# Expert slots: a third buffer for the half of layer one's rows that is turned by DMA, one instruction for each parting and joining, and another order of ScalarE's and GpSimd's work

## The diff under test

It touches the slots from 6 on. The buffers of half 0 (`h0_bufs`) become three; the third is the last of the three buffers of gathered rows, which then alternate between two. With that, the transposing DMA of slot n waits for the low part of slot n - 2 and no longer for that of n - 1, nor for its high part. Each parting into 16-bit planes and each joining, two instructions before, is one of the same elements. ScalarE takes the preceding slot's result (`finish(n - 1)`) before it joins half 0, and GpSimd reads the slot's ids (`find`) before the scatter, gathers after it, and makes half 0's low part after both.

```diff
--- before.py
+++ after.py
@@ -295,11 +295,15 @@
         hs = g_full[:, :, :].rearrange("p a n -> p (a n)")
         yb = y[:, 0:2, :]
         ht = y[:, 2:4, :].rearrange("p a (b n) -> p (a b) n", n=P)
-        h0_bufs = (hs[:, 0:512], ht[:, 0:HALF, :].rearrange("p b n -> p (b n)"))
+        h0_bufs = (hs[:, 0:512], ht[:, 0:HALF, :].rearrange("p b n -> p (b n)"), xg[:, AHEAD - 1, :])
 
         def ht_part(n, h, part):
 
             return ht_parts[n % 2][part][:, h * HALF:(h + 1) * HALF, :]
+
+        def rows_of(n):
+
+            return xg[:, n % AHEAD if n < BY_DMA else n % (AHEAD - 1), :]
 
         def by_pe(n, h):
 
@@ -316,7 +320,7 @@
         def hidden_read(n, h):
 
             if n >= BY_DMA and h == 0:
-                return h0_parted, 2 * (n - BY_DMA + 1)
+                return h0_parted, n - BY_DMA + 1
             return hr_copied, by_pe(n, h)
 
         stage2 = emb[:, :, :].rearrange("p e n -> p (e n)")
@@ -899,7 +903,7 @@
                     pe.wait_ge(x_done, STEPS)
                     pe.wait_ge(turned_copied, STEPS)
                 for k in range(DC):
-                    mm = pe.transpose(x_ps[:, k, :], xg[:, n % AHEAD, k * P:(k + 1) * P], c["ident"][:, :])
+                    mm = pe.transpose(x_ps[:, k, :], rows_of(n)[:, k * P:(k + 1) * P], c["ident"][:, :])
                 mm.then_inc(x_turned, 1)
 
             def look_up(n):
@@ -1542,9 +1546,9 @@
             def turn_rows(n):
 
                 m = n - BY_DMA
-                act.wait_ge(parted, 2 * (m + 1))
+                act.wait_ge(parted, m + 1)
                 if m:
-                    act.wait_ge(joined, 2 * m)
+                    act.wait_ge(joined, m)
                 act.dma_start(out=halves_t.rearrange("p w (k n) -> p (w k) n", n=P),
                               in_=halves.rearrange("p w n -> p (w n)"), transpose=True).then_inc(halves_turned, 16)
 
@@ -1552,20 +1556,22 @@
 
 
                 m = n - BY_DMA
-                here, there = h0_bufs[m % 2], h0_bufs[(m + 1) % 2]
+                here, there = h0_bufs[m % 3], h0_bufs[(m + 1) % 3]
                 act.wait_ge(hr_done, 2 * n + 1)
                 if m == 0:
                     act.wait_ge(h_turned, by_pe(n - 1, 0))
                 else:
-                    act.wait_ge(h0_joined, 2 * m)
-                bits = hr_ps[:, 0, :].bitcast(U16).rearrange("p (n w) -> p n w", w=2)
+                    act.wait_ge(h0_joined, m)
+                bits = hr_ps[:, 0, :].bitcast(U16).rearrange("p (n w) -> p w n", w=2)
                 planes = here.bitcast(U16).rearrange("p (w n) -> p w n", w=2)
-                for w in range(2):
-                    act.activation(planes[:, w, :], bits[:, :, w], ACT.Copy).then_inc(h0_parted, 1)
-                act.wait_ge(h0_parted, 2 * (m + 1))
-                if m:
-                    act.wait_ge(h0_hi_done, m)
-                act.wait_ge(*ht_lo_ready(n - 1, 0))
+                act.activation(planes, bits, ACT.Copy).then_inc(h0_parted, 1)
+                act.wait_ge(h0_parted, m + 1)
+                if m == 0:
+                    act.wait_ge(*ht_lo_ready(n - 1, 0))
+                elif m == 1:
+                    act.wait_ge(x_turned, BY_DMA)
+                else:
+                    act.wait_ge(*ht_lo_ready(n - 2, 0))
                 act.dma_start(out=there.bitcast(U16).rearrange("p (k n) -> p k n", n=P),
                               in_=here.bitcast(U16), transpose=True).then_inc(h0_planes_turned, 16)
 
@@ -1573,13 +1579,12 @@
 
 
                 m = n - BY_DMA
-                here, there = h0_bufs[m % 2], h0_bufs[(m + 1) % 2]
+                here, there = h0_bufs[m % 3], h0_bufs[(m + 1) % 3]
                 act.wait_ge(h0_planes_turned, 16 * (m + 1))
-                bits = here.bitcast(U16).rearrange("p (n w) -> p n w", w=2)
+                bits = here.bitcast(U16).rearrange("p (n w) -> p w n", w=2)
                 planes = there.bitcast(U16).rearrange("p (w n) -> p w n", w=2)
-                for w in range(2):
-                    act.activation(bits[:, :, w], planes[:, w, :], ACT.Copy).then_inc(h0_joined, 1)
-                act.wait_ge(h0_joined, 2 * (m + 1))
+                act.activation(bits, planes, ACT.Copy).then_inc(h0_joined, 1)
+                act.wait_ge(h0_joined, m + 1)
                 act.activation(ht_part(n, 0, 0), here.rearrange("p (b n) -> p b n", n=P),
                                ACT.Relu).then_inc(h0_hi_done, 1)
 
@@ -1589,10 +1594,9 @@
                 act.wait_ge(halves_turned, 16 * (m + 1))
                 act.wait_ge(x_lo_cols, n)
                 act.wait_ge(hr_done, 2 * (n - 1))
-                bits = xt.rearrange("p k n -> p (k n)").bitcast(U16).rearrange("p (n w) -> p n w", w=2)
-                for w in range(2):
-                    act.activation(bits[:, :, w], halves_t[:, w, :], ACT.Copy).then_inc(joined, 1)
-                act.wait_ge(joined, 2 * (m + 1))
+                bits = xt.rearrange("p k n -> p (k n)").bitcast(U16).rearrange("p (n w) -> p w n", w=2)
+                act.activation(bits, halves_t, ACT.Copy).then_inc(joined, 1)
+                act.wait_ge(joined, m + 1)
                 act.activation(xt_hi[:, n % 2, :, :], xt, ACT.Copy).then_inc(x_hi_cols, 1)
 
             def hidden_columns(n, h):
@@ -1706,9 +1710,9 @@
                 if n + 1 == EARLY:
                     columns(n + 1)
                 hidden_columns(n, 1)
+                finish(n - 1)
                 if n >= BY_DMA:
                     join_hidden(n)
-                finish(n - 1)
             finish(NSLOT - 1)
 
         @block.gpsimd
@@ -1778,7 +1782,7 @@
                     pool.indirect_dma_start(out=list_dram, out_offset=bass.IndirectOffsetOnAxis(ap=where[:, last, j:j + 1], axis=0),
                                             in_=entry[:, last, j, :], in_offset=None).then_inc(listed, 16)
 
-            def gather(n):
+            def find(n):
 
                 v = n % IDS
                 if n < EARLY:
@@ -1803,16 +1807,19 @@
                     pool.wait_ge(scattered[n % 2], 16 * ((n - IDS) // 2 + 1))
                 pool.tensor_copy(slot_id[:, v:v + 1], rows[:, :, 0]).then_inc(id_ready, 1)
                 pool.tensor_copy(gate[:, v:v + 1], rows[:, :, 1].bitcast(F32)).then_inc(gate_ready, 1)
+
+            def gather(n):
+                v = n % IDS
                 if n >= AHEAD:
 
-                    if n - AHEAD < BY_DMA:
+                    if n < BY_DMA + AHEAD - 1:
                         pool.wait_ge(x_turned, n - AHEAD + 1)
                     else:
-                        pool.wait_ge(parted, 2 * (n - AHEAD - BY_DMA + 1))
+                        pool.wait_ge(parted, n - (AHEAD - 1) - BY_DMA + 1)
                 pool.wait_ge(id_ready, n + 1)
                 pool.sem_inc(pool_passed, 1)
                 tokens = PICK_TILES * TT if n < EARLY else TOK
-                pool.indirect_dma_start(out=xg[:, n % AHEAD, :], out_offset=None, in_=y_dram[0:tokens, :],
+                pool.indirect_dma_start(out=rows_of(n), out_offset=None, in_=y_dram[0:tokens, :],
                                         in_offset=bass.IndirectOffsetOnAxis(ap=slot_id[:, v:v + 1], axis=0),
                                         bounds_check=tokens - 1, oob_is_err=False).then_inc(gathered[n % AHEAD], 16)
 
@@ -1833,9 +1840,8 @@
                     pool.wait_ge(last_dots, TB)
                 else:
                     pool.wait_ge(halves_turned, 16 * m)
-                bits = xg[:, n % AHEAD, :].bitcast(U16).rearrange("p (n w) -> p n w", w=2)
-                for w in range(2):
-                    pool.tensor_copy(halves[:, w, :], bits[:, :, w]).then_inc(parted, 1)
+                bits = rows_of(n).bitcast(U16).rearrange("p (n w) -> p w n", w=2)
+                pool.tensor_copy(halves, bits).then_inc(parted, 1)
 
             def columns_lo(n):
                 pool.wait_ge(x_hi_cols, n + 1)
@@ -1844,7 +1850,7 @@
 
             def hidden_lo(n, h):
                 if n >= BY_DMA and h == 0:
-                    here = h0_bufs[n % 2].rearrange("p (b n) -> p b n", n=P)
+                    here = h0_bufs[(n - BY_DMA) % 3].rearrange("p (b n) -> p b n", n=P)
                     pool.wait_ge(h0_hi_done, n - BY_DMA + 1)
                     pool.tensor_scalar(here, here, 0.0, None, ALU.max).then_inc(h0_relu_done, 1)
                     pool.wait_ge(h0_relu_done, n - BY_DMA + 1)
@@ -1869,6 +1875,7 @@
                     if n is not None and v_by_pool(n):
                         pool_values(n)
                     if i == LAST and 5 <= f < 5 + EARLY:
+                        find(f - 5)
                         gather(f - 5)
                     if i == LAST and f == FC - 2:
                         write_entries(i - 1, blocks=(0, 1))
@@ -1895,26 +1902,37 @@
             columns_lo(2)
             hidden_lo(1, 0)
             hidden_lo(1, 1)
+            find(EARLY)
             gather(EARLY)
+            find(EARLY + 1)
             gather(EARLY + 1)
             scatter(0)
```

(21 more changed lines are left out.)

## The computation

```python
def _moe2_ref(x, expert_emb, tau, w1, w2):
    ...
    expert_idx = np.argmax(logits, axis=1)
    ...
    gate_w = probs[np.arange(N), expert_idx]
    for e in range(E):
        mask = expert_idx == e
        h = np.maximum(x[mask] @ w1[e], 0.0)
        out[mask] = gate_w[mask, None] * (h @ w2[e])
    return out

def reference(**kwargs):
    attn_out = _attn_ref(q, k, v)      # 8 x 8 x 576 x 64, keys and values pooled by 8
    x = attn_out.transpose(0, 2, 1, 3).reshape(4608, 512)
    x = _moe_ref(x, w_in, w_out, alpha)    # 512 -> 2048 -> 512, leaky unit
    return _moe2_ref(x, expert_emb, tau, w1, w2)   # 8 experts, 512 -> 1024 -> 512
```

## Baseline

| what | value |
|---|---|
| median of 3 runs | 1494.4 us (1492.66 to 1496.41) |
| profiled execution, its own time | 1493.74 us |
| span of the profile | 1492.0 us |
| PE busy | 1434.7 us (96%) |
| POOL (GpSimd) busy | 761.6 us (51%) |
| ACT (ScalarE) busy | 583.5 us (39%) |
| DVE (VectorE) busy | 780.0 us (52%) |

### One profiled run, no edit

The page is one execution under the profiler, slowest core; times in us unless marked ns, Lnnn a source line. Parts: engine busy times, 40 slices in busy tenths (PEclk is TensorE's granted clock), DMA queues, the critical chain, the costliest instruction groups (busy, mean ns, idle before and its releaser), DMA issues. The chain is left out here.

```text
span 1492.0 us, 21797 instructions
## 1 busy us (share of the span) xinstructions
PE 1434.7 (96%) x7469; PEld 1172.6 (79%) x7469; DVE 780.0 (52%) x1498; ACT 583.5 (39%) x1012; POOL 761.6 (51%) x730
## 2 busy tenths in 40 slices
PE   8999999999999999999999999999998899989898
PEld 7888888888888888888888888887776687767676
DVE  6566686667676766676665756800026200261640
ACT  4433322232222222322322225445555565555454
POOL 4642253353342532522422333667777677787874
PEclk9999999999999999999999998999999999999999
DMA  8534141131221311211101213443436733366531
GB/s 247 174 98 152 27 113 43 45 119 29 69 81 37 109 47 44 89 43 28 59 22 43 85 46 118 157 128 85 89 73 176 190 85 80 79 190 157 151 84 33
DMA packets 145480, 138.92 MB, mean 93 GB/s; under 512 B 87900, under 2 KB 104284, under 8 KB 145248
## 3 DMA queue, kind: packets, MB, share of 16 engines
q1 hardware_dynamic: 59200, 99.20, 21.3%
q10 hardware_dynamic: 78144, 19.41, 7.5%
q0 software_dynamic: 8032, 18.93, 4.3%
HBM read 92.34 MB, written 29.43 MB: 82 GB/s over the span
## 5 line engine op out<-in xcount | busy, mean ns | idle before, releaser
L1771 POOL TENSOR_TENSOR g_lo<-g_full,g_hi 128x512 fp32r<-128x512 f32 x144 | 192.9, 1340 | 514.4 <-ACT g_hi L1471 514.4
L818 PE MATMUL h_ps<-x_hi_in,weight_parts 128*128 128x512 f32 x1144 | 376.2, 392 | 0.0
L834 PE MATMUL y_ps<-weight_parts,g_hi 128*128 128x512 f32 x1152 | 359.7, 393 | 0.3 <-POOL g_lo L1771 0.3
L1471 ACT ACTIVATE g_hi<-g_full 128x512 fp32r<-128x512 f32 x144 | 91.1, 633 | 516.9 <-PE y_ps L834 413.6
L940 PE MATMUL y_ps<-weight_parts,x_hi_in 128*128 (+1 forms) x1032 | 249.0, 397 | 15.4 <-issue 15.4
L818 PEld LDWEIGHTS h_ps<-x_hi_in,weight_parts 128*128 128x128 f32 x1144 | 214.8, 188 | 43.9
L834 PEld LDWEIGHTS y_ps<-weight_parts,g_hi 128*128 128x128 f32 x1152 | 213.1, 188 | 45.6 <-POOL g_lo L1771 0.7
L940 PEld LDWEIGHTS y_ps<-weight_parts,x_hi_in 128*128 128x128 f32 x1032 | 196.7, 192 | 60.7 <-issue 19.9
L834 PE MATMUL y_ps<-weight_parts,g_lo 128*128 128x512 f32 x576 | 224.6, 390 | 0.0
L818 PE MATMUL h_ps<-x_lo_in,weight_parts 128*128 128x512 f32 x572 | 222.8, 390 | 0.0
L1128 DVE TENSOR_SCALAR g_full<-h_ps,alpha 128x512 f32<-128x512 f32 x144 | 107.6, 748 | 195.7 <-PE h_ps L818 193.2
(11 more groups left out here) (222 smaller groups left out, 1876.4 us busy)
## 6 DMA issues: line engine op xcount, KB each, us to landing
shared<-in_w SPq DMA_DIRECT2D x8, 2048.0 KB
emb_all<-in_w SPq DMA_DIRECT2D x8, 2048.0 KB, 9.6
y_dram<-y_rows SPq DMA_DIRECT2D x9, 1024.0 KB, 4.3
shared<-in_q SPq DMA_DIRECT2D x34, 256.0 KB, 2.9
shared<-in_v SPq DMA_DIRECT2D x29, 288.0 KB
x_dram<-shared SPq DMA_DIRECT2D x32, 256.0 KB, 3.3
y_rows<-x_dram SPq DMA_DIRECT2D x32, 256.0 KB, 3.5
shared<-in_k SPq DMA_DIRECT2D x26, 288.0 KB, 2.9
```

What stands on the lines that cost most here:

```text
L818: mm = pe.matmul(h_ps[:, f % 2, :], w[:, k, f * P:(f + 1) * P], x[:, k, :], start=(n == 0), stop=(n == 3 * DC - 1))
L834: mm = pe.matmul(y_ps[:, j, :], a[:, f % 2, j * P:(j + 1) * P], w[:, f, :], start=(f == 0 and n == 0), stop=(f == FC - 1 and n == 2))
L1471: act.activation(gh[:, f % 2, :], g_full[:, f % 2, :], ACT.Copy).then_inc(gh_done, 1)
L1771: pool.tensor_tensor(gl[:, f % 2, :], g_full[:, f % 2, :], gh[:, f % 2, :].bitcast(F32), ALU.subtract).then_inc(gl_done, 1)
```

## On the chip

Run time went down by 1.6%.

The changed kernel took 1467.32 us (1465.15 to 1471.22, 4 runs) against 1493.53 us (1488.74 to 1496.41, 4 runs) for the one before; the ratio is 0.9843, 95% interval 0.9822 to 0.9864. The two medians lie 26.2 us apart (a ratio of 0.9825, inside the interval). The profiled execution has a span of 1465.1 us against 1492.0.

A forecast was written before the change was run, and what follows sets the result against it. TensorE was taken to set the expert slots' time except where it stands still for ScalarE and GpSimd. 20 us of 41.1 us of stops plus 4 us of clock gave 1494.4 - 24 = 1470 us, range 1457 to 1487.

The forecast's parts named there:

- 20 of 41.1 us: TensorE's stops in the expert slots, 25.9 us ahead of second-half transposes and 15.2 us ahead of layer one: 20 us won.
- 4 us more come from the clock: Granted clock, 7% down in a disturbed 50 us window (3.5 us), should drop less often with fewer stops: 4 us won.
- The step that names the cause: Transposing DMA waits for GpSimd's low part of the slot before; the third buffer drops that wait, issuing 2.5 us sooner.
- Stops ahead of the transposes: TensorE's 25 stops for the copy feeding the second half's transposes, 25.9 us; most expected gone with the third buffer.
- What that is worth: Most of the 25.9 us of stops ahead of second-half transposes gone, counted within 20 us won of 41.1.
- GpSimd's own load: Ahead of layer one: 9 stops, 15.2 us, waiting for the columns' low part; GpSimd busy 40.54 of 50 us.
- The new order: On GpSimd, the first half's low part stands behind scatter and gather, so part of the idle comes back; no separate size.
- Its cost: In slots where VectorE splits weights, part of the idle comes back as waits for GpSimd; no separate size.
- the forecast's two terms: In the expert slots: 20 us won from TensorE's stops and 4 us from the granted clock.
- The way to a slower kernel: GpSimd hands over first-half low part late in 37 late slots, some 0.6 us more than won: 1500 us; slower 0.05.

## Review

### Why the total came out as predicted, and which step did not

The prediction was a gain of 24 us, for 1470 us: the third buffer lets the transposing DMA go out about 2.5 us sooner, so that PE no longer stops ahead of half 1's transposes; 20 of 41.1 us of PE's stops are won in all, 4 us more come from the clock, and the new order of GpSimd's work costs some of it. Measured: 1467.3 us, a ratio of 0.9843, which of the 1493.5 us of before is 23.4 us. The total is right, and so is the call of a faster kernel: the interval (0.9822 to 0.9864) lies wholly below 1. The step that names the cause is not, and it took luck for the total to come out all the same, since the 20 of 41.1 us was taken without a working.

**The main cause.** The time is won because the third buffer and the new order together take both holds off the slot: the wait of a DMA issue for GpSimd, and a ring of waits between ScalarE and GpSimd. Neither does it by itself. With the third buffer alone added the kernel took 1487.2 us (0.3% less than before), with all but the third buffer 1566.5 us (5.1% more), with all but the new order 1478.7 us (0.8% less), with both but with two instructions for each parting and joining still 1472.4 us (1.3% less), with everything 1467.3 us (1.6% less). Each percentage is against runs of the kernel before on the same chip. Most of the gain comes from the pair, and some 5 us between the medians go with the single instructions, where the intervals of the two ratios (0.9841 to 0.9891 and 0.9822 to 0.9864) overlap.

**Stops ahead of the transposes, right.** From 1060 us on PE waited 25.9 us there before (28.4 us from 1000 us on), and no such wait is left. With the buffer alone it is 1.4 us from 1000 us on. The mechanism was read correctly from one slot: planes ready at 1405.23, DMA issued at 1407.79.

**What that is worth, wrong.** The prediction took a stop that vanishes for time won. With the buffer alone, the stops ahead of the transposes fell from 28.4 to 1.4 us, and those ahead of layer one rose from 15.4 to 34.9 us, all from 1000 us on; a quiet slot, one with VectorE idle, lasted 11.96 us, where it had typically lasted 11.97. PE only stopped at another place, because the slot's length was set elsewhere: parting of the rows on GpSimd, issue of their transposing DMA on ScalarE, half 1's columns, joining of half 0, its low part on GpSimd, scatter, gather, and the next parting. With the buffer alone these pieces, one after the other, measured 2.54 + 0.97 + 2.18 + 3.03 + 1.11 + 2.14 = 11.97 us in one slot, and 11.95 us in a slot of the kernel before. PE needs 11.35 us. The prediction read the stops ahead of layer one as GpSimd's own load; no engine was full for them: over 50 us of quiet slots before the change, ScalarE was busy 30.65 and GpSimd 37.87 us.

**The new order, wrong in its sign.** The prediction knew it only as a cost. It cuts the ring: scatter and gather wait for the preceding result, not for the joining, so they run while ScalarE joins half 0, and only the low part is left behind the joining. With both orders old a quiet slot lasted 11.80 us, with both new 11.35, which is PE's own time. Of the two orders as they were changed here, neither helps alone. With only GpSimd's new, the scatter waited for a result that ScalarE took after the joining, and a slot lasted 12.25 us (1492.2 us in all, where the kernel before took 1489.1 on the same chip); with only ScalarE's new, the result stood in the ring ahead of the joining, and a slot lasted 12.36 us (1493.9 us, against the same 1489.1). Either half by itself gives all of the rest's gain away. No run had the ids read ahead of the scatter as its only new order. The gather started 0.75 us after ids read just ahead of it and 0.30 us after the scatter where they had been read earlier, so by estimate that move alone takes the 11.80 us to 11.35. How much of the new order's gain is due to it stays open.

**Its cost, right in kind.** Beside weight splits GpSimd's pieces grow, and the low part, now last, is late: PE stops 24.6 us for it in 11 places, up to 3.8 us. The last slot has one of them, and the stretch from its layer one to the end went from 23.7 to 28.8 us; with both old orders it was 23.7. The changed kernel's timeline at the end:

```profile
1449.58 1.07 POOL L1830 DMA_INDIRECT out_rows_dram<-y_rows,slot_id  x1 [3.33 <-ACT y_rows L1622]
...
1450.70 1.50 POOL L1855 TENSOR_SCALAR g_full<-g_full 128x512 f32<-128x512 f32 x1
1452.28 1.26 POOL L1857 TENSOR_TENSOR x_lo_in<-g_full,x_lo_in 128x512 fp32r<-128x512 f32 x1
1453.68 4.53 PE L978 MATMUL y_ps<-weight_parts,x_lo_in 128*128 x12 [3.08 <-POOL x_lo_in L1857]
```

The 3.08 us stop is followed by twelve matmuls in 4.53 us, where twelve took 2.88 us just before it: the granted clock had left its upper level of 2.4 GHz (0.76 from 1453 to 1460 us).

**The sizes.** From layer one of slot 7 to the end the profiled kernel took 483.9 us before and 460.7 after, 23.2 less. PE's idle time fell by 16.8 us of that (50.5 to 33.7), and its busy time by 6.3 (433.3 to 427.0) with the same 1897 matmuls. The clock has a part in the busy time, and here the prediction's 4 us are too many. In windows of 50 us from 1000 to 1450 us, four stood below full clock both times, by 7, 7, 3 and 3% before and by 3, 3, 4 and 2% after, which is 10.0 us against 6.0. But in the last window, from 1450 us to the end, it is 5% of 42 us before and 27% of 15 us after, 2.1 against 4.1 us, so that some 2 us are left. Most of the other 4 us of busy time are stops that the list shows too short. In a quiet slot before the change the last matmul ahead of the transposes and the transposes themselves are

```profile
1234.97 0.39 PE L974 MATMUL y_ps<-weight_parts,g_lo 128*128 x1
...
1235.76 0.66 PE L952 MATMUL h_ps<-ident,g_full 128*128 128x128 f32 x4 [0.39 <-ACT g_full L1533]
```

They start 0.79 us apart, where it is 0.24 us in the changed kernel (1214.79 and 1215.03). The stop costs 0.55 us and is listed with 0.39. Summed over all such stops of before from 1000 us on, it is 33.1 us instead of the 28.4 listed. So of the forecast's two terms the stops brought some 21 us and the clock some 2, against 20 and 4.

**The way to a slower kernel, right as a mechanism.** It was said that GpSimd, with scatter and gather first, could hand over half 0's low part late in each of 37 slots, by 0.6 us more than is won, for 1500 us. That sum doesn't come out: 37 times 0.6 is 22 us, for 1517 us. The lateness itself is what happens where one part of the change is left out: with ScalarE's order old, PE stopped 40.5 us in 31 places for the low part, for 1492.2 us; without the third buffer the DMA issue itself waited for the late low part, and PE stopped 105.8 us in 36 places ahead of the transposes, for 1566.5 us.

**VectorE's weight splits.** Beside them GpSimd's low part goes from 1.29 to 1.83 us and its scatter from 1.1 to 2.05 us. The Trainium skill, page "SBUF — State Buffer", section "Who interferes with whom", says that VectorE and GpSimd share a port pair as an exclusive lock, which a VectorE instruction takes where it runs in a two-port mode or has two SBUF inputs while GpSimd reads. By that rule it is these two engines alone that slow each other, and the timelines agree: ScalarE's copy of half 1 takes 0.60 us in both kinds of slot, beside GpSimd's longer pieces. That the lock is the mechanism wasn't tried by itself here.

**Occupancy.** The Trainium skill, page "Perfetto Trace Analysis", section "Identifying the Most-Contended Engine", takes the time spent executing slices as the measure for ScalarE, VectorE and GpSimd. This case's trace doesn't bear out that measure for a ring of waits: with GpSimd's order alone old, ScalarE was busy 27.82 and GpSimd 35.92 of 50 us in quiet slots, and still these two set the slot's 12.36 us.

### What to carry to other kernels

When two engines hand work back and forth, add up the pieces from one instance of an instruction to its next along the waits; if the ring is longer than the busiest engine needs, a buffer that removes a wait outside it only moves the stop to another place. Look for work in the ring that doesn't depend on the piece before it, and ask for both queues what a move puts into the ring, since half of such a move can cost as much as the whole brings. Check the last round by itself: an order that fills gaps in the steady state can put its work on the tail.

### What the runs showed of the hardware

An indirect DMA of GpSimd doesn't start as soon as its data are there: in quiet slots the scatter began 0.92 to 0.94 us after the copy that it waited for, with ScalarE's order alone old and in the changed kernel (copy's end 1209.19, scatter 1210.12), 1.23 us in one slot of either, against 0.16 us when it stood behind GpSimd's own work. The gather began 0.74 to 0.76 us after its ids had been copied just ahead of it, and 0.30 us after the scatter when the ids had been read earlier. One copy of 1024 elements in two planes took GpSimd 1.03 us where two of 512 took 1.17; beside weight splits it was 1.50 us in seven slots and 2.03 in two, against some 2.7 us in nine.
